# Squares and first choices of a fused attention and expert kernel, placed elsewhere around the last heads

## The chip, the cores and the metric

One core of one Trainium2 chip. The time is the device time of one execution in microseconds; the median of the timed executions counts, and lower is better.

## What is computed

The reference is three stages in a row; only the first and the start of the second matter here.

```python
# attention: B, H, S, D = 2, 8, 768, 64, masked by 16 clusters
mask = q_assign[:, :, :, None] == k_assign[:, :, None, :]
scores = np.where(mask, scale * q @ k.T, -1e9)
attn = exp(scores - max); attn = attn / (attn.sum(-1) + 1e-9)
x = (attn @ v).transpose(0, 2, 1, 3).reshape(B * S, H * D)       # 1536 x 512
# router: 8 experts, each token goes to one
xn = x / (norm(x) + 1e-6); en = expert_emb / (norm(expert_emb) + 1e-6)
logits = xn @ en.T / tau
expert_idx = argmax(logits, 1); gate_w = softmax(logits)[expert_idx]
x = gate_w * (relu(x @ w1[e]) @ w2[e])                           # e = expert_idx
# last layer: h = x @ w_in, a rational function g of h, g @ w_out
```

The 1536 rows of x are held as 12 tiles t of 128 rows: tiles 0 to 5 are the first batch (heads 0 to 7), tiles 6 to 11 the second (heads 8 to 15). The norm of a row needs the sum of its squares over all eight heads.

## The kernel before, in words

The program is written per engine, in order, and the engines meet only at semaphores. What stands below is all in the attention stage, the first 291 us.

**A head** has six steps i of 128 queries (`JT` = 6). The steps of two heads are one call of `steps`, written out once for each engine and run in a hardware loop over the pairs; the first pair and the last pair (heads 14 and 15, `end=True`) are separate copies of the code. In a step

- TensorE transposes the 128x768 probabilities PR in two halves (L401), makes the scores of step i+2 (L360, L361), and adds a share of other work: the transposes of a later head's q and k (L334), the dot products with the cluster centres (L342), the one-hots' transposes (L347), the product with V in parts (`values`, L375 and L376), and the transposes back (`back`, L384). `values` of a group waits until the output bank is free, that is until VectorE has put the group before into XO (`xo_done`).
- ScalarE copies the two halves of the transposed probabilities (PTH, L651), takes the exponential of the next step's scores (PR, L624, with the row sum), and then what the step adds: OS (L637, waits for `values`), T (L611), OHT (L616), and the squares (L632).
- VectorE takes the rests of the two halves (PTL, L1040), the row maximum of step i+2 (NM, L953), and what the step adds: five pieces for the cluster choice of the next head (steps 0 and 1), the inverse sums RS (L980, L982), and `normalise` (L988), which writes the group of three tiles of a head to XO.
- GpSimd makes the operands of the next head, among them the parts of V (VS, L855 and L857).

A group is three steps (`GT` = 3); there are 32 groups, and `xo_done` counts them. `square(t)` reads the 512 features of tile t of XO (448 in tiles 6 to 11, where the last head is still missing) and leaves the row sums in nsq; each waits until the square before has counted up `r_act`. ScalarE does the twelve in the last pair of heads, one a step: tiles 0 to 5 in head 14, tiles 6 to 11 in head 15. VectorE does in head 14 the constants of the router (step 3: upper_b, ones_b, one96), the logits of tiles 0 to 5 (step 4, `partial_logits`, L1004) and their six operations of `choices` (step 5, L1012 to L1017). In head 15, step 4, it adds the logits of tiles 6 to 11 over seven heads.

**Behind the last step** TensorE runs both parts of `values` of the last group and then `back`; ScalarE makes OS between them; VectorE waits with RS ready for `back` and writes the last XO. Then come the router's own operations on VectorE (L1101 to L1155), the scatter of the 12 tiles to memory by GpSimd (L892), the read back, and the expert stage.

The semaphore `xo_done` reaches 16 when head 7 is complete, 29 when the first group of head 14 is, and 30 when head 14 is complete.

Of the kernel before, what the change touches and what calls it, by code (L numbers as in the profile page):

```python
# [11 lines left out]
B, H, S, D = 2, 8, 768, 64  # L12
C = 16
HEADS = B * H
HP = HEADS // 2
JT = S // P
DM = H * D
TOK = B * S
NT = TOK // P
# [9 lines left out]
GT = 3  # L29
HG = JT // GT  # L30
GROUPS = HEADS * HG
# [21 lines left out]
def program(nc, q, k, v, cent, emb, tau, w1, w2, w_in, w_out, coef_a, coef_b, cst, tokid, out, dbg=None):  # L53
# [4 lines left out]
    with ExitStack() as ctx:  # L58
# [8 lines left out]
        ident, upper = consts[:, 0:P], consts[:, P:2 * P]  # L67
        desc16, desc8 = consts[:, 256:272], consts[:, 272:280]
        ident_b, upper_b, ones_b = (sb(n, [P, P], BF16) for n in ("ident_b", "upper_b", "ones_b"))
# [520 lines left out]
        def _(act):  # L590
# [36 lines left out]
            def square(t):  # L627

                if t:
                    act.wait_ge(r_act, t)  # L630
                heads = H if t < JT else H - 1
                nc.scalar.activation(junk[:, 0:heads * D].rearrange("p (h d) -> p h d", d=D), features(XO[:, t, :])[:, 0:heads, :], ACT.Square,  # L632
                                     accum_out=nsq[:, t:t + 1]).then_inc(r_act, 1)
# [2 lines left out]
                act.wait_ge(pv_done, HG * g + grp + 1)  # L636
                nc.scalar.activation(OS[:, :], obank[:, 0:GT * P], ACT.Copy).then_inc(os_done, 1)  # L637

            def steps(h0, start=False, end=False):
                for par in range(2):  # L640
                    for i in range(JT):
                        h = h0 + par
                        n = JT * h + i
                        grp, at = i // GT, (i % GT) * P
                        far = end and par == 1
                        if at == 0 and needed(HG * h + grp - 1):

                            act.wait_ge(pv_done, HG * h + grp - 1)
                        for hf in range(2):
                            act.wait_ge(pt_done, 2 * n + 1 + hf)  # L650
                            nc.scalar.activation(PTH[grp][:, 3 * hf:3 * hf + 3, at:at + P],  # L651
                                                 pt_bank[hf].rearrange("p (a q) -> p a q", a=3), ACT.Copy).then_inc(pth_done, 1)
                        if i < 5:
                            exp(h, par, i + 1)
                        elif not far:
                            exp(h + 1, 1 - par, 0)
                        if i == 1 and not (start and par == 0):
                            store(h - 1, 1)
                        if i == 2 and not far:
                            prep_part(h + 1, 1 - par, 4)  # L660
                        if i in (3, 4) and not end:
                            prep_part(h + 2, par, i - 3)
                        if i == 4:
                            store(h, 0)
                        if end and par == 0:

                            act.wait_ge(xo_done, GROUPS // 2)
                            square(i)
                        if far:

                            act.wait_ge(xo_done, GROUPS - HG - 1 + i // GT)
                            square(JT + i)

            act.wait_ge(pool_ready, 4)
# [18 lines left out]
            exp(0, 0, 0)  # L693
            prep_part(1, 1, 1)
            steps(0, start=True)
            with act.Fori(1, HP - 1) as pr:
                steps(2 * pr)
            steps(HEADS - 2, end=True)
            store(HEADS - 1, 1)
            nc.scalar.activation(warm[:, :], ident[:, 0:1], ACT.Sqrt)  # L700
            if dbg is not None:
# [220 lines left out]
        def _(dve):  # L922
# [53 lines left out]
            def inverse_sums(g, par, grp):  # L976

                y = HG * g + grp
                dve.wait_ge(exp_done, GT * (y + 1))
                nc.vector.tensor_scalar(RS[:, :], SM[:, par, GT * grp:GT * (grp + 1)], 1e-9, None, ALU.add).then_inc(rs_done, 1)  # L980
                dve.wait_ge(rs_done, 2 * y + 1)
                nc.vector.reciprocal(RS[:, :], RS[:, :]).then_inc(rs_done, 1)  # L982

            def normalise(g, grp):
                y = HG * g + grp
                dve.wait_ge(rs_done, 2 * y + 2)
                dve.wait_ge(back_done, y + 1)
                nc.vector.tensor_tensor(XO[:, bass.ds(JT * (g // H) + GT * grp, GT), bass.ds(HW * (g % H), HW)],  # L988
                                        obank[:, 0:GT * HW].rearrange("p (j d) -> p j d", d=HW),
                                        RS[:, :].unsqueeze(2).to_broadcast([P, GT, HW]), ALU.mult).then_inc(xo_done, 1)  # L990
# [3 lines left out]
            def follows(ins):  # L994

                nonlocal done
                ins.then_inc(r_dve, 1)
                done += 1
                dve.wait_ge(r_dve, done)

            def partial_logits(t0, heads):

                parts = XO[:, t0:t0 + JT, 0:GCOL].rearrange("p t (h w) -> p t h w", w=HW)[:, :, 0:heads, D:HW]
                follows(nc.vector.tensor_reduce(LG[:, t0:t0 + JT, :], parts.rearrange("p t h e -> p t e h"), AX.X, ALU.add))  # L1004

            def choices(t0):

                ts = slice(t0, t0 + JT)
                wide = [P, JT, E]
                a, b_ = t12[:, 0, ts], t12[:, 1, ts]  # L1010
                lg, eq = LG[:, ts, :], EQ[:, ts, :]
                follows(nc.vector.tensor_reduce(a, lg, AX.X, ALU.max))  # L1012
                follows(nc.vector.tensor_tensor(eq, lg, a.unsqueeze(2).to_broadcast(wide), ALU.is_ge))
                follows(nc.vector.tensor_tensor(eq, eq, desc8.unsqueeze(1).to_broadcast(wide), ALU.mult))
                follows(nc.vector.tensor_reduce(b_, eq, AX.X, ALU.max))
                follows(nc.vector.tensor_tensor(OF[:, :, ts].rearrange("p e t -> p t e"), eq, b_.unsqueeze(2).to_broadcast(wide), ALU.is_equal))
                follows(nc.vector.tensor_copy(OE[:, :, ts], OF[:, :, ts]))  # L1017
# [8 lines left out]
            def steps(h0, start=False, end=False):  # L1026
                for par in range(2):
                    for i in range(JT):
                        h = h0 + par
                        n = JT * h + i  # L1030
                        far = end and par == 1
                        before = not (start and par == 0)
                        if i == 0:
                            if before:
                                normalise(h - 1, 0)
                        for hf in range(2):

                            dve.wait_ge(pth_done, 2 * n + 1 + hf)
                            at = (i % GT) * P
                            nc.vector.tensor_tensor(PTL[i // GT][:, 3 * hf:3 * hf + 3, at:at + P],  # L1040
                                                    pt_bank[hf].rearrange("p (a q) -> p a q", a=3),
                                                    PTH[i // GT][:, 3 * hf:3 * hf + 3, at:at + P].bitcast(F32), ALU.subtract).then_inc(ptl_done, 1)
                        if i < 2 and not far:
                            for m in ((0, 1, 2), (3, 4))[i]:
                                one_hots(h + 1, m)
                        if i < 4:
                            rowmax(h, par, i + 2)
                        elif not far:
                            rowmax(h + 1, 1 - par, i - 4)
                        if before and i == 1:  # L1050
                            inverse_sums(h - 1, 1 - par, 1)
                        if before and i == 2:
                            normalise(h - 1, 1)
                        if i == 4:
                            inverse_sums(h, par, 0)
                        if end and par == 0 and i == 3:
                            follows(nc.vector.tensor_copy(upper_b[:, :], upper))
                            follows(nc.vector.memset(ones_b[:, :], 1.0))
                            follows(nc.vector.memset(one96[:, :, :], 1.0))
                        if end and par == 0 and i == 4:  # L1060
                            dve.wait_ge(xo_done, GROUPS // 2)
                            partial_logits(0, H)
                        if end and par == 0 and i == 5:
                            choices(0)
                        if far and i == 4:

                            dve.wait_ge(xo_done, GROUPS - HG)
                            partial_logits(JT, H - 1)
# [21 lines left out]
            normalise(HEADS - 1, 0)  # L1090
            dve.wait_ge(xo_done, GROUPS - 1)
            inverse_sums(HEADS - 1, 1, 1)
            normalise(HEADS - 1, 1)
            if dbg is not None:
                return
# [183 lines left out]
```

## Time and profile before

| | us |
|---|---|
| median of three timed executions | 811.92 |
| lowest and highest of them | 809.16, 816.36 |
| profiled execution, its device time | 810.35 |
| its span, first to last instruction | 808.5 |
| attention stage within the span | 0 to 291.9 |
| router, until the first scatter | 291.9 to 299.5 |
| scatter and read back | 299.5 to 322.3 |
| experts and last layer | 322.3 to 808.5 |

Over the span TensorE's matmuls are busy for 744.6 us, its weight loads for 694.3, VectorE for 608.6, ScalarE for 466.9 and GpSimd for 348.1 us. A row of a timeline gives the start, the duration, the engine, the line, and in brackets how long the engine was idle before it and what ended the wait; adjacent operations of a kind are one row (x6). Ends of matmuls are modelled, and operations of an engine overlap by their pipelines, so that two starts are the safer measure of a distance.

### The profile page before, as it was taken

Reading aid. Unit: us, or ns where it says so; the run is one execution under the profiler, and the core shown is the slowest. Engines: PE = TensorE matmul, PEld = TensorE weight load, DVE = VectorE, ACT = ScalarE, POOL = GpSimd, SP = SyncE. Lnnn points to the kernel's source line nnn. Section 1 sums busy time; section 2 is a strip of 40 time slices with the busy share of each in tenths; the row PEclk is TensorE's granted clock in tenths of the full one; section 3 lists DMA queues with packets and bytes.
Section 4 is the critical chain, followed back from the end, with each engine's and each line's share of the span. In section 5 each row is a group of like instructions: output and inputs, shape, how many; then the busy total and the mean of one; then the engine's idle time right before and its main releaser. Section 6 shows DMA issues by size and latency. Waiting matters only on the chain.

```text
span 808.5 us, 15460 instructions
## 1 busy us (share of the span) xinstructions
PE 744.6 (92%) x5289; PEld 694.3 (86%) x5290; DVE 608.6 (75%) x977; ACT 466.9 (58%) x884; POOL 348.1 (43%) x330
## 2 busy tenths in 40 slices
PE   7999999999999830899999999989999999999996
PEld 4899999999998720899999999979989999999995
DVE  5789888998888861456676666799987877777773
ACT  5677787787778840221222211467776767777672
POOL 3767667675665018014454344542232222222232
PEclk9899999999999975799999999999999999999999
DMA  9311111111210056134466544730000000000000
GB/s 268 88 31 35 35 46 32 29 39 29 49 39 1 1 174 239 60 124 173 179 237 237 202 160 171 252 106 1 0 28 1 27 1 1 26 0 26 0 26 27
DMA packets 67907, 64.66 MB, mean 80 GB/s; under 512 B 30872, under 2 KB 53528, under 8 KB 67872
## 3 DMA queue, kind: packets, MB, share of 16 engines
q1 hardware_dynamic: 65024, 57.29, 22.1%
q0 software_dynamic: 1920, 6.70, 2.1%
q8 instruction: 19, 0.31, 0.2%
q10 hardware_dynamic: 928, 0.23, 0.1%
q14 instruction: 16, 0.13, 0.0%
HBM read 56.92 MB, written 7.29 MB: 79 GB/s over the span
## 4 chain that ended last, share of the span: by engine, by line
PE 47%; issue 24%; DVE 15%; POOL 9%; ACT 2%; DMA 1%; POOLq 0%; DVEq 0%; SPq 0%; ACTq 0%
PE PS L489 8%; PE PS L490 8%; PE PS L491 8%; PE PS L401 6%; POOL HL L901 6%; DVE NM L953 3%; PE PS L360 3%; PE PS L361 3%; PE PS L375 2%; PE PS L376 2%; PE PS L342 2%; DVE PTL L1040 2%; POOL xs_dram L892 2%; POOL out L910 1%; PE PS L384 1%
## 5 line engine op out<-in xcount | busy, mean ns | idle before, releaser
L489 PE MATMUL PS<-XH,w_high 128*128 128x256 f32 x640 | 183.0, 286 | 5.6 <-DVE XL L1163 2.5
L490 PE MATMUL PS<-XL,w_high 128*128 128x256 f32 x640 | 182.6, 285 | 0.0
L491 PE MATMUL PS<-XH,w_low 128*128 128x256 f32 x640 | 182.6, 285 | 0.0
L825 POOL TENSOR_SCALAR w_high<-w_raw 128x1024 fp32r<-128x1024 f32 x76 | 95.3, 1273 | 134.0 <-DMA w_raw<-in_moe_w 108.7
L901 POOL TENSOR_TENSOR HL<-U,HH 128x512 fp32r<-128x512 f32 x48 | 62.5, 1303 | 186.5 <-ACT HH L759 186.5
L489 PEld LDWEIGHTS PS<-XH,w_high 128*128 128x128 f32 x640 | 124.1, 194 | 8.5 <-issue 4.9
L490 PEld LDWEIGHTS PS<-XL,w_high 128*128 128x128 f32 x640 | 124.2, 194 | 1.7
L491 PEld LDWEIGHTS PS<-XH,w_low 128*128 128x128 f32 x640 | 124.1, 194 | 0.0
L1040 DVE TENSOR_TENSOR PTL<-PS,PTH 128x384 fp32r<-128x384 f32 x192 | 98.1, 551 | 31.0 <-ACT PTH L651 30.7
L1024 DVE TENSOR_TENSOR w_low<-w_raw,w_high 128x1024 fp32r<-128x1024 f32 x80 | 112.0, 1429 | 9.3 <-issue 9.2
L651 ACT ACTIVATE PTH<-PS 128x384 fp32r<-128x384 f32 x192 | 84.8, 489 | 47.2 <-PE PS L401 46.7
L953 DVE TENSOR_REDUCE NM<-PS 128x1 f32<-128x768 f32 x96 | 90.9, 947 | 1.5 <-PE PS L361 1.5
L401 PE MATMUL PS<-consts,PR 128*128 128x128 f32 x576 | 83.7, 281 | 6.4 <-ACT PR L624 4.7
L624 ACT ACTIVATE PR<-PS,NM 128x768 f32<-128x768 f32 x96 | 86.9, 905 | 1.9 <-DVE NM L953 1.9
L734 ACT ACTIVATE HH<-PS 128x512 fp32r<-128x512 f32 x32 | 19.2, 599 | 109.3 <-PE PS L491 109.3
L489 PE MATMUL PS<-w_high,HH 128*128 128x512 f32 x192 | 75.7, 394 | 4.7 <-POOL HL L901 3.1
L401 PEld LDWEIGHTS PS<-consts,PR 128*128 128x128 f32 x576 | 66.9, 145 | 15.1 <-ACT PR L624 6.3
L490 PE MATMUL PS<-w_low,HH 128*128 128x512 f32 x192 | 75.3, 392 | 0.0
L491 PE MATMUL PS<-w_high,HL 128*128 128x512 f32 x192 | 74.8, 390 | 0.0
L360 PE MATMUL PS<-B,A 128*128 128x512 f32 x192 | 73.8, 384 | 0.9 <-POOL A L866 0.9
L489 PE MATMUL PS<-HH,w_high 128*128 128x256 f32 x256 | 73.2, 286 | 0.0
L490 PE MATMUL PS<-HL,w_high 128*128 128x256 f32 x256 | 72.5, 283 | 0.0
(174 smaller groups left out, 1699.0 us busy)
## 6 DMA issues: line engine op xcount, KB each, us to landing
w_raw<-in_moe_w SPq DMA_DIRECT2D x64, 512.0 KB, 8.1
xs<-xs_dram SPq DMA_DIRECT2D x9, 578.0 KB, 7.3
w_raw<-in_moe_w_in SPq DMA_DIRECT2D x8, 512.0 KB, 7.6
w_raw<-in_moe_w_out SPq DMA_DIRECT2D x8, 512.0 KB, 5.9
QK<-in_q SPq DMA_DIRECT2D x16, 192.0 KB, 3.0
V<-in_v SPq DMA_DIRECT2D x16, 192.0 KB, 2.4
QK<-in_k SPq DMA_DIRECT2D x15, 192.0 KB, 3.2
xs_dram<-zeros SPq DMA_DIRECT2D x1, 578.0 KB, 3.5
```

The costliest lines, as they stand in the source:

```text
L360: nc.tensor.matmul(o[:, lo:hi], A1[par][:, cols], B1[par][:, lo:hi], start=True, stop=False)
L401: last = nc.tensor.transpose(pt_bank[hf][:, j * P:(j + 1) * P], PR[i % 2][:, c:c + P], ident)
L489: nc.tensor.matmul(o, wh, xh, start=first, stop=False)
L490: nc.tensor.matmul(o, wh, xl, start=False, stop=False)
L491: return nc.tensor.matmul(o, wl, xh, start=False, stop=last)
L624: nc.scalar.activation(PR[i % 2][:, :], s_bank(i % 2), ACT.Exp, bias=NM[:, par, i:i + 1], accum_out=SM[:, par, i:i + 1]).then_inc(exp_done, 1)
L651: nc.scalar.activation(PTH[grp][:, 3 * hf:3 * hf + 3, at:at + P], pt_bank[hf].rearrange("p (a q) -> p a q", a=3), ACT.Copy).then_inc(pth_d ...
L825: return nc.gpsimd.tensor_scalar(HIGH[par][:, p, :], RAW[par][:, p, :], 1.0, 0.0, ALU.mult, ALU.add)
L901: nc.gpsimd.tensor_tensor(HL[:, g:g + 2, :].rearrange("p a t -> p (a t)"), U[j % 2][:, :], HH[:, g:g + 2, :].rearrange("p a t -> p (a t)") ...
L953: nc.vector.tensor_reduce(NM[:, par, i:i + 1], s_bank(i % 2), AX.X, ALU.max, negate=True).then_inc(max_done, 1)
L1024: nc.vector.tensor_tensor(LOW[par][:, p, :], RAW[par][:, p, :], HIGH[par][:, p, :].bitcast(F32), ALU.subtract).then_inc(w_low, 1)
L1040: nc.vector.tensor_tensor(PTL[i // GT][:, 3 * hf:3 * hf + 3, at:at + P], pt_bank[hf].rearrange("p (a q) -> p a q", a=3), PTH[i // GT][:, 3 ...
```

## The change

Nothing is computed otherwise; the same operations are placed elsewhere.

- On ScalarE the loop over pairs ends with heads 8 and 9. The pairs 10/11 and 12/13 are copies of the code of their own. Squares 0, 1, 2, 3 stand in step 5 of heads 10, 11, 12, 13, square 4 in step 0 and square 5 in step 5 of head 14. Squares 6, 7, 8 stay in steps 0, 1, 2 of head 15. Squares 9, 10, 11 move from its steps 3, 4, 5 behind the last step, ahead of the last OS.
- On VectorE the three constants, the logits of tiles 0 to 5 and their six choices move out of head 14 and stand behind the last step, after the last RS and ahead of the last `normalise`. The wait on `xo_done` ahead of the logits goes.
- TensorE, GpSimd and the DMA queues are as before.

```diff
@@ ScalarE
-            def steps(h0, start=False, end=False):
+            def steps(h0, start=False, end=False, first=JT):
@@
-                        if end and par == 0:
+                        if i == 5 and first + par < JT:
                             act.wait_ge(xo_done, GROUPS // 2)
-                            square(i)
-                        if far:
-                            act.wait_ge(xo_done, GROUPS - HG - 1 + i // GT)
+                            square(first + par)
+                        if end and par == 0 and i == 0:
+                            square(JT - 2)
+                        if far and i < GT:
+                            act.wait_ge(xo_done, GROUPS - HG - 1)
                             square(JT + i)
@@
-            with act.Fori(1, HP - 1) as pr:
+            with act.Fori(1, HP - 3) as pr:
                 steps(2 * pr)
-            steps(HEADS - 2, end=True)
+            steps(HEADS - 6, first=0)
+            steps(HEADS - 4, first=2)
+            steps(HEADS - 2, end=True, first=JT - 1)
+            for t in range(JT + GT, NT):
+                act.wait_ge(xo_done, GROUPS - HG)
+                square(t)
             store(HEADS - 1, 1)
@@ VectorE, steps
-                        if end and par == 0 and i == 3:
-                            follows(nc.vector.tensor_copy(upper_b[:, :], upper))
-                            follows(nc.vector.memset(ones_b[:, :], 1.0))
-                            follows(nc.vector.memset(one96[:, :, :], 1.0))
-                        if end and par == 0 and i == 4:
-                            dve.wait_ge(xo_done, GROUPS // 2)
-                            partial_logits(0, H)
-                        if end and par == 0 and i == 5:
-                            choices(0)
@@ VectorE, behind the last step
             inverse_sums(HEADS - 1, 1, 1)
+            follows(nc.vector.tensor_copy(upper_b[:, :], upper))
+            follows(nc.vector.memset(ones_b[:, :], 1.0))
+            follows(nc.vector.memset(one96[:, :, :], 1.0))
+            partial_logits(0, H)
+            choices(0)
             normalise(HEADS - 1, 1)
```

## Rows read from the trace of the kernel before

**Rows 1.** Windows of one steady head, head 14, head 15: start:end length, busy us of each engine

```profile
237.95:254.60 16.65, 16.53 (x124) 15.39 (x122) 14.69 (x30) 12.98 (x29) 10.49 (x12) 1.00 0.00 0
254.60:271.55 16.95, 15.41 (x112) 14.04 (x109) 15.62 (x34) 15.51 (x39) 7.59 (x8) 1.00 0.00 1
271.55:287.62 16.07, 12.48 (x85) 11.14 (x83) 12.92 (x32) 13.76 (x36) 0.00 (x0) 1.00 0.01 2
```

**Rows 2.** PE timeline, 243 to 292: start us, us, engine, line, op [idle before <-releaser]

```profile
245.67 1.01 PE L401 MATMUL PS<-consts,PR 128*128 128x128 f32 x6
...
262.54 0.88 PE L401 MATMUL PS<-consts,PR 128*128 128x128 f32 x6 [0.46 <-ACT PR L624]
...
265.45 0.87 PE L401 MATMUL PS<-consts,PR 128*128 128x128 f32 x6 [0.23 <-ACT PR L624]
...
267.91 0.82 PE L401 MATMUL PS<-consts,PR 128*128 128x128 f32 x6
...
270.91 0.87 PE L401 MATMUL PS<-consts,PR 128*128 128x128 f32 x6 [0.85 <-ACT PR L624]
...
273.47 0.41 PE L375 MATMUL PS<-PTH,VS 128*128 128x384 f32 x1 [0.99 <-DVE XO L988]
...
274.59 0.82 PE L401 MATMUL PS<-consts,PR 128*128 128x128 f32 x6
...
284.80 0.88 PE L401 MATMUL PS<-consts,PR 128*128 128x128 f32 x6 [0.47 <-ACT PR L624]
```

**Rows 3.** ScalarE timeline, 236 to 291: steps that open a head, squares, OS

```profile
237.95 0.87 ACT L651 ACTIVATE PTH<-PS 128x384 fp32r<-128x384 f32 x2 [0.85 <-PE PS L401]
...
254.60 0.87 ACT L651 ACTIVATE PTH<-PS 128x384 fp32r<-128x384 f32 x2 [0.91 <-PE PS L401]
...
268.50 0.62 ACT L632 ACTIVATE junk<-XO 128x512 bf16<-128x512 f32 x1
...
269.11 0.86 ACT L651 ACTIVATE PTH<-PS 128x384 fp32r<-128x384 f32 x2
...
285.56 0.88 ACT L651 ACTIVATE PTH<-PS 128x384 fp32r<-128x384 f32 x2
...
289.98 0.49 ACT L637 ACTIVATE OS<-PS 128x384 f32<-128x384 f32 x1 [2.98 <-PE PS L376]
```

**Rows 4.** Line L632 alone, the squares: duration ns min/median/max, first and last start

```profile
L632 ACT ACTIVATE junk<-XO x12: 577/620/652, 256.2 to 286.3; 128x512 bf16<-128x512 f32 x6, 128x448 bf16<-128x448 f32 x6
```

**Rows 5.** VectorE timeline, 244 to 292: PTL, RS, XO and the pieces that move

```profile
245.05 1.02 DVE L1040 TENSOR_TENSOR PTL<-PS,PTH 128x384 fp32r<-128x384 f32 x2
...
260.63 0.88 DVE L980 TENSOR_SCALAR RS<-SM 128x3 f32<-128x3 f32 x1
...
261.64 0.99 DVE L1040 TENSOR_TENSOR PTL<-PS,PTH 128x384 fp32r<-128x384 f32 x2
...
265.98 0.22 DVE L1057 CAST upper_b<-consts 128x128 bf16<-128x128 f32 x1
...
266.72 1.02 DVE L1040 TENSOR_TENSOR PTL<-PS,PTH 128x384 fp32r<-128x384 f32 x2
...
268.81 0.85 DVE L1004 TENSOR_REDUCE LG<-XO 128x48 f32<-128x384 f32 x1
...
271.50 0.19 DVE L1012 TENSOR_REDUCE t<-LG 128x6 f32<-128x48 f32 x1
...
272.94 0.38 DVE L988 TENSOR_TENSOR XO<-PS,RS 128x216 f32<-128x216 f32 x1
...
291.52 0.38 DVE L988 TENSOR_TENSOR XO<-PS,RS 128x216 f32<-128x216 f32 x1 [3.63 <-PE PS L384]
```

**Rows 6.** GpSimd timeline, 255 to 310

```profile
260.48 1.00 POOL L857 TENSOR_TENSOR VS<-V,VS 128x384 fp32r<-128x384 f32 x1
...
299.52 1.15 POOL L892 DMA_INDIRECT xs_dram<-XO,pos_i  x1 [34.31 <-DVE XO L1139]
```

**Rows 7.** ScalarE timeline, 0 to 20: its longest wait put down to issue

```profile
2.13 1.28 ACT L594 ACT_TABLE_LOAD   x1 [2.00 <-issue]
```

## The prediction, made before the changed kernel ran

> **What bounds the kernel now.** I read the windows first, to see in which heads the change can act at all. In a steady head TensorE is busy for nearly all of its 16.65 us; its work sets the pace, and ScalarE has 3.67 us of slack [rows 1]. Head 14 has less work for TensorE (no transposes for a head 16), yet takes 16.95 us: ScalarE's busy time goes from 12.98 to 15.51 us, VectorE's from 14.69 to 15.62, while TensorE's falls to 15.41. Head 15 is at 16.07 us, with TensorE busy for only 12.48 [rows 1]. So in the last two heads something other than TensorE sets the end. Then the timelines show what. TensorE's transposes wait 0.46, 0.23, 0.85 and 0.47 us for PR, which ScalarE makes, and `values` waits 0.99 us for XO, which VectorE makes [rows 2]. Squares stand in front of PTH [rows 3], and the choices in front of that XO [rows 5].
>
> What is saved there reaches the end whole: GpSimd starts the scatter right behind VectorE's router chain, which hangs on the last XO [rows 5, 6], and nothing of the expert stage can start before the scatter. The price is 1 us for 1 us; the rest of the kernel only moves.
>
> **Squares of heads 10 to 13: nothing.** ScalarE is idle for 0.85 us at the end of step 5, before the first PTH of the next head [rows 3]. A square's slot, from its start to that of the next operation, is 269.11 - 268.50 = 0.61 us [rows 3]; the longest of the twelve lasts 0.652 [rows 4]. Cover left: 0.85 - 0.61 = 0.24 us, and TensorE is what ends that idle time. The wait on `xo_done` is for head 7 and long met. If the cover were gone, each would cost 0.61, four 2.44. Square 4 stands where square 0 stood: no change.
>
> **Leaving the loop early.** The code of two more pairs is straight. The trace has one such exit, before head 14: ScalarE's idle time there is 0.91 us against 0.85 at the head before, both ended by TensorE [rows 3]. So an exit costs 0 to 0.06 us and is hidden. From the other side, the longest time that the trace puts down to issue on ScalarE is 2.00 us, at the very start [rows 7]. I take the near row: nothing.
>
> **Head 14, step 2.** Square 1 stood ahead of PTH. Without it PTH is 0.61 us earlier, but PTL does not follow: VectorE's RS, a 3-column operation, lasts 0.88 us and ends at 261.51, just behind GpSimd's VS, which runs from 260.48 to 261.48 [rows 5, 6]; PTL starts at 261.64. In the steady head the next transposes start 245.67 - 245.05 = 0.62 us behind the PTL [rows 2, 5]. So they move from 262.54 to 261.64 + 0.62 = 262.26: gain 0.28.
>
> The rows show an RS held until GpSimd's operation ends. The Trainium skill (SBUF — State Buffer, "Who interferes with whom") says that a VectorE `tensor_scalar` in a 2-port mode and a GpSimd operation exclude each other for a whole instruction; the trace agrees, with 261.51 behind 261.48. By a model without this rule the step would give 0.46, all of TensorE's wait, and the sum would be 0.18 larger.
>
> **Head 14, step 3.** The distance to the next transposes was 265.45 - 262.54 = 2.91 us, of which 0.23 were waiting for PR [rows 2]. Square 2, ahead of PTH, is gone; TensorE's own work remains: gain 0.23. Step 4 was TensorE's already (267.91 - 265.45 = 2.46, no wait): gain 0.
>
> **Head 14, step 5.** PTH came 269.11 - 267.91 = 1.20 us behind the transposes, 0.61 of which was square 4 [rows 2, 3]. PR and the next transposes follow PTH by 270.91 - 269.11 = 1.80. Without the square the distance is 1.20 - 0.61 + 1.80 = 2.39 instead of 3.00: gain 0.61, within the 0.85 that TensorE waited. Square 5, which now stands behind PR, needs 0.61; between the start of PR and the next PTH there is room, as in every step 5 above.
>
> **Head 15, step 0.** `values` waited 0.99 us for XO [rows 2], which VectorE wrote at 272.94, behind the six choices from 271.50 on: 1.44 us [rows 5]. Without them, the logits (0.85) and the constants (266.72 - 265.98 = 0.74), XO is written before `values` is due: gain 0.99. The step then takes 274.59 - 270.91 - 0.99 = 2.69 us [rows 2]; the chain through PTH and PR needs only the 2.39 of the paragraph above, so TensorE's own work bounds it. Another 0.1 to 0.2 may be hidden, since matmuls behind one another overlap and the waited one did not.
>
> **Head 15, the rest.** Squares 6 to 8 stay, with their waits. Square 9 stood where TensorE bound. Square 10 pushed the last PTH to 285.56 - 284.80 = 0.76 us behind the transposes [rows 2, 3]; step 5 of head 14 gave 1.20 - 0.61 = 0.59 without a square. Gain 0.17.
>
> **Behind the last step.** ScalarE's last PTH ends at 286.44, and OS starts at 289.98: 3.54 us [rows 3]. Three squares with a wait on `r_act` each need 3 x 0.61 = 1.8 us by their slots, 2.6 if each took as long as the 0.88 of a pair of PTH. Hidden, with 0.9 us or more to spare. VectorE is idle for 3.63 us before the last XO [rows 5]; it gets 0.74 + 0.85 + 1.44 = 3.03 us. Hidden, with 0.6 to spare; GpSimd is idle there (34.31 us before the scatter [rows 6]), so that nothing holds these operations as it holds RS. If the cover were short, each missing tenth would be a tenth at the end, since the last `normalise` is queued behind them and the whole router behind that.
>
> **Sum.** 0.28 + 0.23 + 0.61 + 0.99 + 0.17 = 2.28 us less. Bounds: 2.9 if RS is ahead of VS (0.18), the overlap of matmuls (0.2) and two remaining short waits (0.2) come on top; 1.3 if head 15's step 0 gives nothing because another wait stands there.
>
> The profiled execution would go from 810.35 to 808.0 us. It lies 1.57 below the median of the three. I take as the time before the middle of all four executions shown, (810.35 + 811.92) / 2 = 811.1, and predict 811.1 - 2.3 = 808.8 us.
>
> **Rivals.**
>
> *R1, a new wait takes part of it.* In step 0 of head 15, PR or the row maximum is late instead of XO, and the 0.99 does not come: 1.29 us less, 809.8. For it: ScalarE and VectorE both do dense work there. Against: both run earlier by the 1.12 us gained before, and lose a square or the choices in front of it.
>
> *R2, the steady heads pay.* The squares in step 5 of heads 10 to 13 cost their whole slot: 2.44 us back against a gain of 2.28, 811.3. Against: the 0.85 us of idle time. It needs the square to start late by over 0.24 us.
>
> *R3, slower.* The two added exits into straight ScalarE code stall for instructions, each as long as the 2.00 us at the start [rows 7]. The idle time at step 5 leaves 0.24 us of cover, so the price is 2 x (2.00 - 0.24) = 3.52 us, 1.24 more than the gain: 812.3. It turns the sign from 2.28 / 2 + 0.24 = 1.38 us a stall. Against: the exit that exists costs 0.06 at most.
>
> *R4, nothing moves.* The slack behind the last step is what counts, and VectorE's moved pieces do not fit: they would have to last 3.63 + 2.28 = 5.91 us, twice what they do. 811.1.
>
> **How the numbers follow.** Forecast (1.9 to 2.9 us less) 0.72; R1 0.13; R2 0.06; R3 0.05; R4 0.04. Their own times lie between 808.2 and 812.3. To this comes the scatter of the executions, which is wider than all of them: 809.16 to 816.36 for the same kernel. Low: the fastest execution less the best gain and some 0.8 of further scatter, 809.16 - 2.9 - 0.8 = 805.5. High: R3's 812.3 and the 1.2 by which a median may sit above the middle that I took, 813.5. About 1% is what a measurement of this kernel can tell from no change; that is 8.1 us, and no case reaches it. Only scatter could: faster 0.02, same 0.96, slower 0.02.
>
> **What would show it.** Right: heads 10 to 13 keep 16.6 us; head 14 takes about 15.8 and head 15 up to its last `values` about 14.9; no idle time of TensorE ended by XO in step 0 of head 15; RS in step 1 of head 14 still lasts 0.88 us; ScalarE still waits for L376 before the last OS, about 1 us, and VectorE about 0.6 before the last XO; the first scatter starts at about 297.2 instead of 299.52. Wrong: a PTH in step 0 of heads 11 to 14 with a square or issue as the reason for its lateness, or the last XO right behind the choices.

## The result, and the profile after

| | before | changed |
|---|---|---|
| median of 22 timed executions each, us | 813.4 | 810.46 |
| lowest to highest | 809.16 to 816.36 | 806.21 to 812.86 |
| profiled execution, device time and span | 810.35, 808.5 | 808.60, 806.8 |

The ratio to the kernel before is 0.9965, with a 95% interval of 0.9952 to 0.9977: 1.9 to 3.9 us less. That is below the 1% of the prediction's bound, and clear of zero.

The windows of the changed kernel show the same three heads as [rows 1] (start:end length, then busy us of TensorE's matmuls, its weight loads, VectorE, ScalarE, GpSimd).

```profile
238.91:255.49 16.58, 16.46 (x124) 15.33 (x121) 14.63 (x30) 13.54 (x31) 10.44 (x12) 1.00 0.00 0
255.49:271.40 15.91, 15.45 (x112) 14.14 (x109) 14.39 (x30) 13.18 (x32) 7.59 (x8) 1.00 0.00 1
271.40:286.11 14.71, 12.31 (x85) 11.04 (x83) 11.68 (x25) 13.15 (x34) 0.00 (x0) 1.00 0.01 2
```

A steady head, here head 13, has kept its length (16.58 us) with a square in it: ScalarE's busy time is 13.54 instead of 12.98. Head 14 went from 16.95 to 15.91 us and head 15, up to the last group's products, from 16.07 to 14.71. Together that is 2.40 us.

TensorE's timeline, for [rows 2]:

```profile
263.20 0.92 PE L401 MATMUL PS<-consts,PR 128*128 128x128 f32 x6 [0.23 <-DVE PTL L1047]
...
265.94 0.82 PE L401 MATMUL PS<-consts,PR 128*128 128x128 f32 x6
...
268.37 0.82 PE L401 MATMUL PS<-consts,PR 128*128 128x128 f32 x6
...
270.75 0.88 PE L401 MATMUL PS<-consts,PR 128*128 128x128 f32 x6 [0.23 <-ACT PR L624]
...
273.24 0.85 PE L401 MATMUL PS<-consts,PR 128*128 128x128 f32 x6
...
278.64 0.88 PE L401 MATMUL PS<-consts,PR 128*128 128x128 f32 x6 [0.80 <-ACT PR L624]
...
283.48 0.87 PE L401 MATMUL PS<-consts,PR 128*128 128x128 f32 x6 [0.47 <-ACT PR L624]
...
286.11 0.41 PE L375 MATMUL PS<-PTH,VS 128*128 128x384 f32 x1 [1.14 <-DVE XO L995]
```

The wait of 0.99 us for XO in step 0 of head 15 is gone. The kernel before waited for PR five times in these two heads, four times in [rows 2] and once more in front of step 3 of head 15:

```profile
279.96 0.88 PE L401 MATMUL PS<-consts,PR 128*128 128x128 f32 x6 [0.81 <-ACT PR L624]
```

Of the five the first (0.46) has become a wait of 0.23 us for PTL, the second (0.23) is gone, the third (0.85) is down to 0.23, and two are unchanged: the one in front of step 3 of head 15 (0.80, where square 7 was left between OS and PTH) and the last (0.47).

ScalarE's timeline, for [rows 3]:

```profile
254.45 0.65 ACT L632 ACTIVATE junk<-XO 128x512 bf16<-128x512 f32 x1
...
255.49 0.87 ACT L651 ACTIVATE PTH<-PS 128x384 fp32r<-128x384 f32 x2 [0.29 <-PE PS L401]
...
270.57 0.66 ACT L632 ACTIVATE junk<-XO 128x512 bf16<-128x512 f32 x1
...
271.40 0.87 ACT L651 ACTIVATE PTH<-PS 128x384 fp32r<-128x384 f32 x2
...
284.82 0.58 ACT L632 ACTIVATE junk<-XO 128x448 bf16<-128x448 f32 x1
...
285.58 0.58 ACT L632 ACTIVATE junk<-XO 128x448 bf16<-128x448 f32 x1
...
286.35 0.59 ACT L632 ACTIVATE junk<-XO 128x448 bf16<-128x448 f32 x1
...
288.47 0.49 ACT L637 ACTIVATE OS<-PS 128x384 f32<-128x384 f32 x1 [1.45 <-PE PS L376]
```

VectorE's, for [rows 5], and GpSimd's, for [rows 6]:

```profile
261.52 0.88 DVE L987 TENSOR_SCALAR RS<-SM 128x3 f32<-128x3 f32 x1
...
262.53 0.99 DVE L1047 TENSOR_TENSOR PTL<-PS,PTH 128x384 fp32r<-128x384 f32 x2
...
271.28 0.37 DVE L995 TENSOR_TENSOR XO<-PS,RS 128x216 f32<-128x216 f32 x1
...
286.30 0.20 DVE L1091 CAST upper_b<-consts 128x128 bf16<-128x128 f32 x1
...
289.16 0.19 DVE L1024 CAST OE<-OF 128x48 bf16<-128x48 f32 x1
290.04 0.38 DVE L995 TENSOR_TENSOR XO<-PS,RS 128x216 f32<-128x216 f32 x1 [0.69 <-PE PS L384]
```

```profile
261.37 1.01 POOL L864 TENSOR_TENSOR VS<-V,VS 128x384 fp32r<-128x384 f32 x1
...
298.03 1.15 POOL L899 DMA_INDIRECT xs_dram<-XO,pos_i  x1 [32.56 <-DVE XO L1142]
```

The distances between the transposes that open the steps, from the two timelines:

| step | before, us | changed, us | gain | predicted |
|---|---|---|---|---|
| head 14, steps 0 and 1 | 5.55 | 5.55 | 0 | 0 |
| step 2 | 3.01 | 2.78 | 0.23 | 0.28 |
| step 3 | 2.91 | 2.74 | 0.17 | 0.23 |
| step 4 | 2.46 | 2.43 | 0.03 | 0 |
| step 5 | 3.00 | 2.38 | 0.62 | 0.61 |
| head 15, step 0 | 3.68 | 2.49 | 1.19 | 0.99 |
| steps 1 to 4 | 10.21 | 10.24 | -0.03 | 0 |
| step 5, to the last group's first product | 2.82 | 2.63 | 0.19 | 0.17 |
| from there to the first scatter | 11.90 | 11.92 | -0.02 | 0 |
| sum | 45.54 | 43.16 | 2.38 | 2.28 |

The two profiled executions differ by 1.75 us only. The changed one began later: its first exponential starts at 18.84 us instead of 18.11, and head 0 takes another 0.14 us more. In the other executions that were profiled here the first exponential starts at 17.91 to 21.33 us. The earliest of these carries the whole change (e_rs_sq7), and the start at 21.21 us has ScalarE's code of before (e_dve_only), so the start scatters whatever the change does. Only two traces have the code of before on both engines (18.11 and 18.23 us), so a small share of the change in the start is not excluded. Behind the first scatter both take the same, 509.0 and 508.8 us.

### The profile page after: what moved, and what is told of

The parts are those of the page before. It is cut to its first block, busy times and chain, and to the rows that moved or that the text cites. A ratio compares the mean times of both kernels' runs of the same rounds, so it can differ in the third digit from the quotient of the medians.

```text
span 806.8 us, 15365 instructions
## 1 busy us (share of the span) xinstructions
PE 747.4 (93%) x5289; PEld 696.4 (86%) x5290; DVE 608.2 (75%) x977; ACT 467.4 (58%) x884; POOL 348.9 (43%) x330
## 4 chain that ended last, share of the span: by engine, by line
PE 48%; issue 24%; DVE 15%; POOL 9%; ACT 2%; DMA 1%; POOLq 0%; DVEq 0%; ACTq 0%
PE PS L489 8%; PE PS L490 8%; PE PS L491 8%; PE PS L401 6%; POOL HL L908 6%; DVE NM L960 3%; PE PS L360 3%; PE PS L361 3%; PE PS L342 3%; PE PS L375 2%; PE PS L376 2%; POOL xs_dram L899 2%; DVE PTL L1047 1%; POOL out L917 1%; DVE RS L987 1%
```

## The experiments

Each kernel of this study asserts the bounds of the experts as they are loaded; the kernel before and the changed one load them without. So there are two controls, and all comparisons are with them, or by distances within the attention stage, which has no such load. The edit common to all:

```diff
             return [nc.values_load(table[0:1, r, bass.ds(e, 1)], ..., min_val=bottom[r], max_val=top[r],
-                                   skip_runtime_bounds_check_because=WHY) for r in rows]
+                                   ) for r in rows]
```

"The stretch" below is from the transposes of head 14, step 0, to the first product of the last group; "the tail" is from there to the first scatter. The length of a head is taken between the first exponentials of two heads.

### The controls

> The changed kernel itself, with one addition that all kernels of this study carry: the expert bounds that each engine loads from memory are asserted as they are loaded. It is the control. Its attention stage should be the changed kernel's: 31.24 us from the transposes of head 14 step 0 to the first product of the last group, 11.92 from there to the first scatter. The assertions should cost under 3 us over the expert stage. Ratio to the kernel before 0.994 to 1.000.

> The kernel before with the same assertions as all kernels here. The control of before: attention as in the trace of before (33.64 us from the transposes of head 14 step 0 to the first product of the last group). The assertions add the same as in the other control, which stood about 4 us above the changed kernel, so 816 to 819; against the control of after 2 to 3 us more.

| | median, us | ratio to before, 95% | stretch | tail |
|---|---|---|---|---|
| control of after | 815.59 | 1.0017 (0.9998 to 1.0036) | 31.26 | 13.49 |
| control of before | 815.54 | 1.0037 (1.0011 to 1.0063) | 33.69 | 11.93 |

The stretches are those of the two kernels. The assertions cost more than I expected: from the first scatter to the end, the control of after takes 512.3 us instead of 508.8, and its ratio to the kernel before, 1.0017, lies above the 0.994 to 1.000 that I gave. The 2 to 3 us that I expected between the controls do not show in their medians (815.59 and 815.54; the intervals of the ratios overlap); the size of the change rests on the 22 executions of each kernel above, and on the traces. The median of the control of after looks 2 to 3 us too high: of the seven other kernels here with several executions each, the control of before among them, six stand 2.0 to 3.0 us lower against it than the distances in their traces give (VectorE only stands 0.7 higher). What lifts it was not found. The tail of 13.49 us is not the change's; it has its own paragraph below.

### Each half of the change alone

> Only ScalarE's part of the change: the squares moved, VectorE's constants, logits and choices back in head 14. By the prediction the terms of steps 2, 3, 5 and the last step stay (0.23, 0.17, 0.62, 0.19 as the changed kernel shows them, 1.2 together) and the one of head 15 step 0 goes, so the stretch from head 14 step 0 to the last group's first product is 31.24 + 1.19 = 32.4 us, and the step 0 of head 15 is back at about 3.7 us with a wait for XO. Rival: it was the squares that delayed XO; then that step stays near 2.5 and the stretch near 31.3.

> Only VectorE's part: constants, logits and choices behind the last step, the squares where they were. By the prediction step 0 of head 15 falls from 3.68 to about 2.5 us and the rest of head 14 keeps its waits for PR (0.46, 0.23, 0.85): the stretch is 33.64 - 1.2 = 32.4 us. Rival: without room on ScalarE the wait for XO is followed by one for PR; then step 0 stays over 3 us and the stretch over 33.

> ScalarE's part only, a second look at the same kernel. In the first look step 0 of head 15 took 5.14 us: 1.45 us of waiting for XO, and then matmuls at half the clock (products every 0.32 us instead of 0.17). If the clock fell by chance, as it did behind the last step in some kernels and not in others, this look has the wait of about 1.45 us again and a step 0 of 3.7 to 4.0; if the longer wait always brings it, step 0 is again at 5.1.

```diff
ScalarE only:  block.scalar of after, block.vector of before
VectorE only:  block.scalar of before, block.vector of after
```

| | stretch, us | step 5 of head 14 | step 0 of head 15 | gain in the stretch |
|---|---|---|---|---|
| before | 33.64 | 3.00 | 3.68 | |
| ScalarE only, second trace | 33.01 | 2.43 | 4.21 | 0.63 |
| VectorE only | 32.47 | 2.99 | 2.47 | 1.17 |
| both | 31.24 | 2.38 | 2.49 | 2.40 |

VectorE's half alone gives 1.17 us, the 1.2 that I expected of it (the prediction's own term was 0.99), and nothing else moves. ScalarE's half alone gives 0.63, less than the 1.2 that I expected: of the 0.57 us that it wins in step 5 of head 14, 0.53 is lost again in step 0 of head 15. TensorE gets there earlier, but XO does not, since the choices still stand in front of it. TensorE's row there, in the second trace:

```profile
275.84 0.41 PE L374 MATMUL PS<-PTH,VS 128*128 128x384 f32 x1 [1.44 <-DVE XO L994]
```

The wait for XO was 0.99 us [rows 2] and is 1.44. So the halves are not additive: 0.63 + 1.17 = 1.80, and together 2.40. The medians of the timed executions, 815.32 for ScalarE only and 817.45 for VectorE only, do not follow the traces (the second is above both controls) and are too close to them to add anything.

In the first trace of ScalarE's half the stretch was 34.56 us, longer than before. Windows of that trace, ahead of and behind the end of the wait for XO (the column behind the busy times is the granted clock of TensorE):

```profile
273.50:276.60 3.10, 1.63 (x10) 1.29 (x11) 2.89 (x10) 2.40 (x7) 0.00 (x0) 1.00 0.01 3
276.60:280.00 3.40, 3.39 (x13) 3.30 (x14) 1.66 (x3) 1.02 (x3) 0.00 (x0) 0.50 0.00 0
```

And the same place in the second trace:

```profile
275.80:279.20 3.40, 3.36 (x21) 3.27 (x22) 2.87 (x6) 2.30 (x6) 0.00 (x0) 1.00 0.00 0
```

The wait for XO is the same in both (1.45 and 1.44 us), but in the first trace TensorE went on at a granted clock of 0.50, that is 1.2 instead of 2.4 GHz, for 3.4 us. Step 0 of head 15 took 5.14 us there and 4.21 in the second trace, a little above the 3.7 to 4.0 expected for the full clock; with the steps behind it that is the 1.55 us between the two stretches.

### The slack behind the last step

> The changed kernel with the sum of the logits of tiles 0 to 5 made three times instead of once behind the last step (the same result each time). Two more operations of 0.92 us from start to start: 1.84 us against the 0.69 us for which VectorE still waited before its last XO. If the cover is what the prediction says, the distance from the last group's first product to the first scatter grows by 1.84 - 0.69 = 1.15, from 11.92 to 13.1 us. Rival: the whole of the added work counts (13.8), or none of it does since the chain runs elsewhere (11.9). Where TensorE's clock falls to half behind the wait for XO, as it did in the control of after (13.49), the products take 1.6 us longer and give that much more cover: then 13.5 stays.

> The changed kernel with the logits of tiles 0 to 5 summed five times instead of once behind the last step: 4 x 0.90 = 3.60 us more, against a cover of 0.69 us, or of 2.27 where TensorE's clock is at half behind the wait for XO. So the distance from the last group's first product to the first scatter is 11.92 + 3.60 - 0.69 = 14.8 us with either clock, since now VectorE ends last in both. Rival: what is added there is hidden or counts whole; 11.9 to 13.5, or 15.5.

```diff
             partial_logits(0, H)
+            for n in range(2):                # 4 in e_tail_fullest
+                nc.vector.tensor_reduce(LG[:, 0:JT, :], (as in partial_logits)).then_inc(extra, 1)
+                dve.wait_ge(extra, n + 1)
             choices(0)
```

Both compute the same sum again and leave out nothing. With two more sums the tail was 13.49 us, where 13.1 was expected with the full clock and 13.5 with half of it; it was at half, so this trace does not tell the cover's size (the median was 814.42 us). With four more, in a single execution, it was 14.78, expected 14.8, and the granted clock was 1.00 in the products. VectorE there:

```profile
290.25 3.48 DVE L1096 TENSOR_REDUCE LG<-XO 128x48 f32<-128x384 f32 x4
...
295.00 0.19 DVE L1024 CAST OE<-OF 128x48 bf16<-128x48 f32 x1
295.22 0.38 DVE L995 TENSOR_TENSOR XO<-PS,RS 128x216 f32<-128x216 f32 x1
```

The last XO follows the last choice with no wait. The four operations and their gaps take 3.5 us and the tail grew by 14.78 - 11.92 = 2.86: the cover was 0.65, against the 0.69 us of waiting in the changed kernel. Beyond it the tail pays 1 for 1.

### Straight code instead of the loop

> The changed kernel with ScalarE's remaining loop over pairs written out too, so that heads 2 to 13 are straight code (six copies instead of two). The rival R3 of the prediction has a stall for instructions at each copy. My reading is that there is none: every head from 2 to 13 stays at 16.60 us and ScalarE's idle time before the first PTH of a head stays at 0.85 us. By R3 the heads at a pair's start would be longer by up to 1.8 us.

```diff
-            with act.Fori(1, HP - 3) as pr:
-                steps(2 * pr)
+            for pr in range(1, HP - 3):
+                steps(2 * pr)
```

Heads 2 to 10 take 16.57 to 16.62 us, head 11 16.18 and heads 12 and 13 16.62 and 16.59, as in the changed kernel with its loop (16.58 to 16.61, 16.18, 16.61 and 16.58). The stretch is 31.25. ScalarE's idle time before the first PTH of heads 2 to 10 is 0.91 us in straight code, and 0.85 in most of the same heads in the loop. This is one execution, but every head in it agrees: there is no stall for instructions, and R3 falls.

### Two squares in one step

> The changed kernel with the squares of the first batch in pairs in step 5 of heads 10, 11 and 12, none in head 13 and in step 0 and step 5 of head 14. One square left 0.30 us of ScalarE's idle time; the second needs 0.77 behind the first, so the next head's first PTH comes 0.47 us late. The rival R2 of the prediction has this on the path: 0.47 a head, heads 10, 11 and 12 at 17.07. My reading is that step 0 of a head hides it: ScalarE is idle for another 1.30 us before the second PTH, and TensorE has V's products to do between: heads stay at 16.60. Head 14 and 15 as in the control, less 0.1 at most.

```diff
-                        if i == 5 and first + par < JT:
+                        if i == 5 and first + par < 3:
                             act.wait_ge(xo_done, GROUPS // 2)
-                            square(first + par)
+                            for t in (2 * (first + par), 2 * (first + par) + 1):
+                                square(t)
-                        if end and par == 0 and i == 0:
-                            square(JT - 2)
```

Both expectations fell. The three heads that follow a pair of squares, 11, 12 and 13, took 18.20, 17.92 and 17.91 us, where the control has 16.17, 16.63 and 16.60: 2.0 and 1.3 us each, and not 0 or 0.47 (heads 1 to 13 together 4.6 us longer, the median 817.33 us). Heads 14 and 15 are as expected: the stretch is 31.20 us. ScalarE, TensorE, VectorE and GpSimd around the start of head 12:

```profile
224.99 0.64 ACT L631 ACTIVATE junk<-XO 128x512 bf16<-128x512 f32 x1
...
225.63 0.85 ACT L650 ACTIVATE PTH<-PS 128x384 fp32r<-128x384 f32 x2
...
230.63 0.90 ACT L623 ACTIVATE PR<-PS,NM 128x768 f32<-128x768 f32 x1 [1.46 <-DVE NM L958]
```

```profile
227.84 1.89 DVE L972 TENSOR_TENSOR AEQ<-AEQ,consts 128x192 f32<-128x192 f32 x1
```

```profile
227.69 1.83 POOL L850 TENSOR_TENSOR B<-T,B 64x768 fp32r<-64x768 f32 x1
```

```profile
231.76 0.87 PE L400 MATMUL PS<-consts,PR 128*128 128x128 f32 x6 [1.41 <-ACT PR L623]
```

PTH comes late, as expected: 1.00 us behind the transposes that open the head, at 224.63, instead of 0.62. VectorE's third piece for the cluster choice, AEQ times a constant, has both inputs in SBUF. It starts 0.15 us after GpSimd's subtraction (also two inputs in SBUF) and lasts 1.89 us instead of 0.36, to 0.21 us behind the end of that subtraction at 229.52. The row maximum NM, PR and TensorE's transposes follow late, with a wait of 1.41 us, and step 1 of the head takes 3.98 us instead of 2.41. Of these 1.6 us head 12 gets 0.26 back in steps 2 and 3, since its RS now misses VS and lasts 0.15 us; head 11, whose RS was not held before either, gets nothing back and has another 0.43 in step 2. The same two instructions in the changed kernel:

```profile
241.28 0.36 DVE L974 TENSOR_TENSOR AEQ<-AEQ,consts 128x192 f32<-128x192 f32 x1
```

```profile
241.34 1.99 POOL L852 TENSOR_TENSOR B<-T,B 64x768 fp32r<-64x768 f32 x1
```

There VectorE is first, by 0.06 us. The Trainium skill (SBUF — State Buffer, "Who interferes with whom") states that a VectorE instruction with two SBUF inputs contends with a GpSimd instruction that reads SBUF, and that whoever is first holds the shared pair to its end; these two rows agree with it on the VectorE side. GpSimd's operation, second there, lasts 1.99 instead of 1.83 us: 0.16 more, where VectorE's was still running for 0.30.

### Two squares, with that product out of the way

> As e_two_squares, and one of VectorE's pieces for the cluster choice, the product with its two inputs in SBUF, moved from step 0 to step 1 of every head. In e_two_squares that product lasted 1.89 us instead of 0.36: it came 0.15 us behind the start of GpSimd's subtraction, where it starts 0.07 to 0.09 us ahead of it in the changed kernel. If this hold, and not the late PTH, made heads 10 to 12 1.3 to 1.6 us longer, they are back at 16.60 us. If the late PTH itself costs, they are at 17.07; if the cause is neither, they stay at 17.9 to 18.2.

```diff
-                            for m in ((0, 1, 2), (3, 4))[i]:
+                            for m in ((0, 1), (2, 3, 4))[i]:
```

Heads 11, 12 and 13 take 16.88, 16.82 and 16.81 us. The 16.60 that I expected is missed by 0.2 us, since the edit costs something everywhere: heads 2 to 10, without squares ahead of them, take 16.80 to 16.84 here. Against these the pairs of squares cost 0.08 us at most, and the product lasts 0.35 us in heads 2 to 13. (Head 11 has lost its 16.18: its RS is now held for 0.77 us, as in the other heads.) Heads 11 and 12 are the clean comparison. In head 13 one hold has taken the place of another: RS lasts 0.15 us, and VectorE's last piece for the cluster choice 0.71 instead of 0.36.

```profile
248.84 0.71 DVE L976 TENSOR_TENSOR OH<-AEQ,AM 128x192 bf16<-128x192 f32 x1
```

But steps 0 and 1, where a late PTH would show, take 3.14 and 2.41 to 2.42 us in heads 11, 12 and 13 as in head 10, which has no squares ahead of it. So, in the one execution of this kernel, the late PTH is hidden by what TensorE has to do in step 0, and the 1.3 us were the hold.

### RS out of GpSimd's way

> The changed kernel with the inverse sums RS of the group before moved from the end of step 1 to step 2, behind the row maximum and in front of the normalise that uses them. In 15 heads RS meets GpSimd's VS and lasts 0.88 us instead of 0.16. If that hold is on TensorE's path, as the term of step 2 took it, every head from 1 on falls from 16.60 to the 16.18 us of head 11, where RS came first: 13 heads x 0.42 = 5.5 us less in all. Rival: the steady heads are TensorE's own and the hold is hidden: heads stay at 16.60 and the time does not move.

```diff
-                        if before and i == 1:
-                            inverse_sums(h - 1, 1 - par, 1)
                         if before and i == 2:
+                            inverse_sums(h - 1, 1 - par, 1)
                             normalise(h - 1, 1)
```

Heads 2 to 13 take 16.17 to 16.21 us, and head 1 16.10. The median is 807.78 us, ratio 0.9933 (0.9910 to 0.9956) to the kernel before, and 7.8 us below the control of after. The distances say less: from head 1 to head 14 it is 210.43 instead of 215.44 us, 5.0 (twelve heads; head 11 was at 16.18 before), and 0.5 in the stretch (30.77), 5.5 in all, which is what I expected. The distances carry this result; the rest of the 7.8 is about what that control's median seems to stand too high. That the sum fits so well is in part luck: I counted thirteen heads, of which twelve had anything to give, and nothing for the last two. RS and VS in head 13:

```profile
244.09 0.16 DVE L986 TENSOR_SCALAR RS<-SM 128x3 f32<-128x3 f32 x1
```

```profile
242.12 1.01 POOL L863 TENSOR_TENSOR VS<-V,VS 128x384 fp32r<-128x384 f32 x1
```

The RS of the group before, which VS held for 0.88 us in the changed kernel, lasts 0.16 in all heads. The gain of a steady head is in steps 2 and 3, the two behind the RS of step 1 (2.46 and 2.81 us instead of 2.74 and 2.95). That it is the hold and not RS's place in the order is shown by head 11 of the changed kernel: RS stands where it always did, comes 0.14 us ahead of VS, lasts 0.16 us, and the head takes 16.18.

> RS later, as in e_rs_later, and squares 7 and 8 one step later each, in steps 2 and 3 of head 15 instead of 1 and 2. In step 1 the square stands between OS and PTH, and TensorE then waits 0.80 us for PR; in step 3 ScalarE was idle for 0.64 us. So the distance from step 2 to step 3 of head 15 should fall from 2.96 to about 2.39, the chain's own length, and nothing else change: 0.57 us less than e_rs_later over the last two heads, about 807 in all. Rival: the wait comes back one step later, at the square in step 2; then nothing is won.

```diff
on top of the edit above
-                        if far and i < GT:
+                        if far and i in (0, 2, 3):
                             act.wait_ge(xo_done, GROUPS - HG - 1)
-                            square(JT + i)
+                            square(JT + (0, None, 1, 2)[i])
```

The stretch is 30.19 us instead of 30.77, 0.58 less, and the step from 2 to 3 of head 15 fell from 2.96 to 2.39. PTH now follows OS at once:

```profile
269.93 0.49 ACT L636 ACTIVATE OS<-PS 128x384 f32<-128x384 f32 x1 [0.33 <-PE PS L375]
270.32 0.87 ACT L650 ACTIVATE PTH<-PS 128x384 fp32r<-128x384 f32 x2
```

The median is 806.59 us, ratio 0.9926 (0.9899 to 0.9953), with the assertions in it. This is the fastest kernel here, ahead of both that the study began with; from e_rs_later the whole times alone would not tell it apart.

## Why the prediction was right, point by point

**The place of the loss and of the gain.** Right. The last two heads were bound by ScalarE and VectorE, and the gain in them, 2.40 us, came at the first scatter whole (the tail is 11.92 us against 11.90).

**What bounds a steady head.** Wrong. The prediction read TensorE's 16.53 busy us of 16.65 [rows 1] as a pace set by TensorE's own work. e_rs_later takes 0.42 us out of each such head without touching TensorE, by moving one VectorE operation. The busy share hid it: in the head read there the transposes behind RS and PTL show no wait but last 1.01 us instead of 0.82 (245.67 in [rows 2]), and in e_rs_later TensorE is busy for the whole of a head:

```profile
234.33:250.52 16.19, 16.19 (x122) 15.34 (x121) 14.01 (x30) 13.54 (x33) 10.46 (x12) 1.00 0.00 0
```

No term of the sum rested on this reading.

**The sum.** 2.28 predicted, 2.38 in the traces, 1.9 to 3.9 by the executions. Three terms were off by little. Step 0 of head 15 gave 1.19 instead of 0.99: what the wait hid was the overlap of matmuls behind one another, which the prediction named and left out (its first product now starts 0.13 us behind the last scores, where 0.28 was left beside the wait, and the second 0.18 behind the first instead of 0.26). Step 2 gave 0.23 instead of 0.28: TensorE's transposes now wait for PTL, which is RS's hold passed on, and start 0.67 us behind it instead of the 0.62 taken from the steady head. Step 3 gave 0.17 instead of 0.23 though no wait is left in it; its first product comes 0.27 us behind the last scores instead of 0.13, and why was not looked into. The list of waits in the prediction leaves out the 0.81 us for PR in head 15; square 7 stayed there, and so did the wait.

**RS and VS (step 2).** Right, and worth more than the step: RS lasts 0.88 us again and ends at 262.40, GpSimd's VS at 262.38. That this hold is on TensorE's path was only argued then. e_rs_later shows it, in every head from 1 to 13 but head 11, whose RS already came first (16.18 us).

**Squares of heads 10 to 13.** Right that they cost nothing: 16.60, 16.18, 16.61 and 16.58 us. Wrong in what lies behind the cover. The prediction put the price of a square that outgrows its 0.24 us at its slot, 0.61 at most. The two-square runs show two other numbers: a late PTH by itself costs nothing, since step 0 has slack on ScalarE; but it pushes a VectorE instruction past the start of a GpSimd one, and that costs 1.3 to 2.0 us a head. The distance from that edge is 0.06 to 0.09 us in the heads of the changed kernel, as in the kernel before, and nothing in the prediction saw it.

**Leaving the loop.** Right: heads 10 to 13 of the changed kernel, behind the exits, keep their lengths, and e_straight has no stall either.

**Head 14 step 5 and head 15 step 0.** The terms were right only together. The prediction added 0.61 and 0.99 as if each stood by itself; ScalarE's half alone won the first and lost it to the second.

**Behind the last step.** Right: VectorE waits for 0.69 us (0.6 predicted), ScalarE for 1.45 (0.9 or more); the squares there are 0.77 us from start to start, between my 0.61 and 0.88. e_tail_fullest confirms the cover.

**The base.** The median of the kernel before over 22 executions is 813.4, not the 811.1 that I took from four. The predicted 808.8 lies below the measured 810.46 for that reason: 813.4 - 2.3 would have been 811.1, within 0.7 us of it.

**The rivals.** R1 did not come: step 0 of head 15 has no wait at all. R2 and R3 fell, with the correction above. R4 fell.

## What to carry to other kernels

Work that only has to be done some time belongs where its own engine waits, but the size of the wait is half of the question: look also at which instruction of a neighbour the next one of that engine narrowly precedes. Where one engine releases another, price two edits that feed the same step together, since the first alone may only lengthen the wait that the second removes. And an instruction of three columns that lasts as long as its neighbour's large one is not a small instruction: moving it by one step was worth more than twice the change studied here. A busy share near 100% does not show that an engine sets the pace either.

## What the runs showed of the hardware that was not expected

**The clock behind a short wait.** TensorE waits for XO in front of the last group's products, for 1.14 us, or 1.32 where the squares stand as before. In 4 of the 14 traces (the control of after, VectorE only, two more sums, straight code) it then goes on at a granted clock of 0.50, that is at 1.2 GHz, and the tail takes 13.48 or 13.49 us instead of 11.9; in the others, with the same waits, it does not. The control of after:

```profile
288.03 0.66 PE L374 MATMUL PS<-PTH,VS 128*128 128x384 f32 x1 [1.14 <-DVE XO L994]
```

```profile
288.00:291.40 3.40, 3.37 (x11) 3.40 (x12) 2.79 (x12) 0.85 (x4) 0.00 (x0) 0.50 0.00 0
```

The same window of the changed kernel:

```profile
286.10:288.30 2.20, 2.19 (x12) 2.02 (x12) 1.88 (x8) 0.83 (x4) 0.00 (x0) 1.00 0.00 0
```

The wait is 1.14 us in both, so its length does not decide. Nor does TensorE's busy time just ahead of the products, 1.50 of 3.00 us in both. What does was not settled. In the changed kernel the clock falls as well, but from 291.11 us on, where TensorE has 0.34 us of work in 3.00 and loses nothing:

```profile
291.11:294.11 3.00, 0.34 (x2) 0.13 (x2) 2.59 (x12) 1.15 (x2) 0.00 (x0) 0.50 0.85 272
```

An early fall is worth 1.6 us in the trace that has it, two thirds of the change, and so it is one likely source of the scatter between executions of one kernel.

**The edge of a hold.** 0.06 us ahead of GpSimd's subtraction VectorE's product lasts 0.36 us; 0.15 us behind it, 1.89.
